# Weight 1 is prepared inside the attention stage, and the probabilities move into the third weight slot

## What was changed

`prob` and `prob_tr` move into the memory of the third window slot (`RING + 2 * WIN_BYTES` on), so that the raw weight 2, which lands there, is loaded after the last x write. The raw weight 1 is loaded at unit 2 instead of 12, its sums, high and low parts are made inside the units, and its four stores to DRAM are made there too. The parts of x for the first super and its last sum move from the end of the stage into units 11 to 15. GpSimd makes the denominators of a unit ahead of its value sums. q and k are fetched two units ahead instead of three. ScalarE's `weight_high(2)` moves from the end of quad 0 to the place ahead of it.

```diff
@@ -163,12 +163,11 @@
                 return t
 
         low, high = Room(MID + MID_BYTES, CSUM), Room(CSUM + 2 * GS + 2 * 4 * T, limit - base)
-
-        sums = Room(CSUM + GS, CSUM + 2 * GS)
+        third = Room(RING + 2 * WIN_BYTES, RING + 3 * WIN_BYTES)
         COLS = 2 * SLOTS + 4
         PROBS = 2 * SLOTS * KW
         qk = [high.tile(f"qk{i}", [P, 2, S]) for i in range(3)]
-        prob = []
+        prob = [third.tile(f"prob{i}", [P, PROBS + 4]) for i in range(3)]
         qk_down = high.tile("qk_down", [P, 2, SD])
         x_down = high.tile("x_down", [P, SD])
         band = high.tile("band", [P, 140], BF16)
@@ -180,17 +179,15 @@
 
         prob_tl = [low.tile(f"prob_tl{i}", [KW, 2, TURNED * P]) for i in range(2)]
         REST = HALF + 2 * SD
-        prob_tr = [sums.tile(f"prob_tr{i}", [HALF, 2, REST]) for i in range(2)]
+        prob_tr = [third.tile(f"prob_tr{i}", [HALF, 2, REST]) for i in range(2)]
         ident = low.tile("ident", [P, P])
         ident_b = low.tile("ident_b", [P, P], BF16)
-        zeros_b = high.tile("zeros_b", [P, 512], BF16)
+        zeros_b = low.tile("zeros_b", [P, 512], BF16)
         row_max = low.tile("row_max", [P, COLS])
         neg_max = low.tile("neg_max", [P, 4])
         row_sum = low.tile("row_sum", [P, COLS])
         row_den = low.tile("row_den", [P, COLS])
         row_inv = low.tile("row_inv", [P, COLS])
-        for i in range(3):
-            prob.append(low.tile(f"prob{i}", [P, PROBS + 4]))
 
         two_banks = [ctx.enter_context(nc.psum_tensor(f"banks{i}", [P, 1024], F32)) for i in range(4)]
         bank = [two_banks[i // 2][:, i % 2 * 512:i % 2 * 512 + 512] for i in range(8)]
@@ -384,14 +381,14 @@
 
             def kept_in_ready(n):
 
-                if n < 1:
-                    sp.wait_ge(s_early, 16 * 8)
+                if n < 2:
+                    sp.wait_ge(s_early, 16 * 12)
                 else:
-                    sp.wait_ge(s_kept[n % 3], 16 * len(range(n % 3 + (3 if n % 3 < 1 else 0), n + 1, 3)))
+                    sp.wait_ge(s_kept[n % 3], 16 * len(range(n % 3 + (3 if n % 3 < 2 else 0), n + 1, 3)))
 
             def kept_mid_ready(n):
                 if n < 1:
-                    sp.wait_ge(s_early, 16 * 8)
+                    sp.wait_ge(s_early, 16 * 12)
                 else:
                     sp.wait_ge(s_keptm[n % 3], 16 * len(range(n % 3 + (3 if n % 3 < 1 else 0), n + 1, 3)))
 
@@ -485,8 +482,8 @@
             load_qk(1)
             load_qk(2)
             for u in range(UNITS):
-                if u + 3 < UNITS:
-                    load_qk(u + 3)
+                if 3 <= u + 2 < UNITS:
+                    load_qk(u + 2)
                 load_v(u)
                 if u + 1 < UNITS:
                     load_v_four(u + 1)
@@ -494,23 +491,24 @@
                     load_raw(0)
                 if u == 1:
                     load_raw_mid(0)
-                if 6 <= u < 10:
-                    keep_early(kept_in[0], flat_f32(win[0][:, :, :, :, :]), s_wlo, 1, u - 6)
-                if 10 <= u < 12:
-                    keep_early(kept_mid[0], flat_f32(mid[0][:, :, :, :]), s_mlo, 1, 2 * (u - 10))
-                    keep_early(kept_mid[0], flat_f32(mid[0][:, :, :, :]), s_mlo, 1, 2 * (u - 10) + 1)
-                if u == 12:
+                if u == 2:
                     load_raw(1)
-                if u == 14:
-                    load_raw(2)
+                if 5 <= u < 9:
+                    keep_early(kept_in[0], flat_f32(win[0][:, :, :, :, :]), s_wlo, 1, u - 5)
+                if 9 <= u < 13:
+                    keep_early(kept_in[1], flat_f32(win[1][:, :, :, :, :]), s_wlo, 2, u - 9)
+                if 13 <= u < 15:
+                    keep_early(kept_mid[0], flat_f32(mid[0][:, :, :, :]), s_mlo, 1, 2 * (u - 13))
+                    keep_early(kept_mid[0], flat_f32(mid[0][:, :, :, :]), s_mlo, 1, 2 * (u - 13) + 1)
 
             sp.wait_ge(s_x, UNITS)
+            load_raw(2)
             for n in range(N1):
                 if 3 <= n + 2 < Q1:
                     load_raw(n + 2)
                 elif Q1 <= n + 2 < N1:
                     load_win(n + 2)
-                if 1 <= n + 1 < Q1:
+                if 2 <= n + 1 < Q1:
                     keep_win(n + 1)
                 if 1 <= n < Q1:
                     keep_mid(n)
@@ -605,7 +603,7 @@
                 pool.wait_ge(s_b, BLOCKS * (n - 2))
                 for old in ([n - 3] if n - 3 < Q1 else []) + [kept]:
                     if old < 1:
-                        pool.wait_ge(s_early, 16 * 8)
+                        pool.wait_ge(s_early, 16 * 12)
                     else:
                         pool.wait_ge(s_keptm[old % 3], 16 * len(range(old % 3 + (3 if old % 3 < 1 else 0), old + 1, 3)))
                 pool.dma_start(flat_f32(mid[n % 3][:, :, :, :]), kept_mid[kept]).then_inc(s_mid[n % 3], 16)
@@ -645,8 +643,8 @@
 
             for t in range(UNITS + 1):
                 if t > 0:
+                    denominators(t - 1)
                     value_sums(t - 1)
-                    denominators(t - 1)
                     normalise(t - 1)
                 if t == 2:
                     weight_sums(0)
@@ -654,12 +652,14 @@
                     weight_low(0)
                 if t == 5:
                     plain_low(0)
+                if t == 6:
+                    weight_sums(1)
+                if t == 8:
+                    weight_low(1)
                 if t == 10:
                     x_sums(0)
-                if t == UNITS:
+                if t == 13:
                     x_last_sum(0)
-            weight_sums(1)
-            weight_low(1)
             weight_sums(2)
             weight_low(2)
             for n in range(N1):
@@ -1125,8 +1125,6 @@
                     x_high(s, 5)
                 tanh(n, C21)
                 tanh(n, C12)
-                if n == 0:
-                    weight_high(2)
                 if n + 1 < Q1:
                     plain_high(n + 1)
                 if n == N1 - 1:
@@ -1147,13 +1145,20 @@
                 if t == 3:
                     weight_high(0)
                     plain_high(0)
-                if t == 13:
+                if t == 7:
+                    weight_high(1)
+                if t == 11:
                     x_high(0, 1)
                     x_high(0, 7)
-                if t == UNITS:
+                if t == 12:
                     x_high(0, 6)
                     x_high(0, 2)
+                if t == 13:
                     x_high(0, 5)
+                if t == 14:
+                    x_high(0, 4)
+                if t == 15:
+                    x_high(0, 3)
                 if t == UNITS:
                     copy_c(0, C11)
                 if 1 <= t <= UNITS:
@@ -1161,9 +1166,7 @@
                     copy_local(t - 1, 1)
                 if t == UNITS:
                     copy_c(0, C22)
-                    x_high(0, 4)
-                    x_high(0, 3)
-                    weight_high(1)
+            weight_high(2)
             first_quad(0, skip=2)
             for n in range(1, N1):
                 first_quad(n)
@@ -1321,18 +1324,22 @@
                     inverses(t - 1)
                 if t + 1 < UNITS:
                     averages(t + 1)
-                if t == 13:
+                if t == 11:
                     x_low(0, 1)
                     x_low(0, 7)
+                if t == 12:
+                    x_low(0, 6)
+                    x_low(0, 2)
+                if t == 13:
+                    x_low(0, 5)
+                if t == 14:
+                    x_low(0, 4)
+                if t == 15:
+                    x_low(0, 3)
                 if t < UNITS:
                     local_sum(t)
-                if t == UNITS:
-                    x_low(0, 6)
                 if t >= 2:
                     write_x(t - 2)
-
-            x_low(0, 2)
-            x_low(0, 5)
 
             def add_c(n, i):
 
@@ -1411,9 +1418,7 @@
                 if last:
                     x_low(s, 2)
 
-            x_low(0, 4)
             write_x(UNITS - 1)
-            x_low(0, 3)
             for n in range(N1):
                 first_quad(n)
             add_block(N1 - 2, 4)
```

## The program it belongs to

```python
def _attn_ref(q, k, v):              # 4 x 8 heads, 576 positions, 64 wide
    factor = 4
    # q_d, k_d, v_d: means of 4 positions; softmax attention on them
    out_d = sm_attn(q_d, k_d, v_d)
    out_up = np.repeat(out_d, factor, axis=2)
    mask = np.abs(pos[:, None] - pos[None, :]) < factor
    scores = np.where(mask, scale * np.matmul(q, k.transpose(0, 1, 3, 2)), -1000000000.0)
    # softmax of the scores, then
    out_local = np.matmul(attn, v)
    return (out_up + out_local).astype(np.float32)

def _moe_ref(x, w_in, w_out):        # 2304 tokens, 512 -> 2048 -> 512
    h = x @ w_in
    g = h - np.tanh(h)
    return (g @ w_out).astype(np.float32)

def _moe2_ref(x, w_gate, w_val, w_out):   # 512 -> 1536 -> 512
    gate = 1.0 / (1.0 + np.exp(-(x @ w_gate)))
    val = x @ w_val
    return (gate * val @ w_out).astype(np.float32)

# attention, then both in turn; x = attention out as (B*S, H*D)
```

## Where the time went without the edit

| | before |
|---|---|
| time, median of three | 949.2 us (948.9 to 951.32) |
| profiled execution | 949.2 us, span 947.1 us |
| PE busy | 901.8 us (95%) |
| DVE busy | 577.1 us (61%) |
| ACT busy | 387.3 us (41%) |
| POOL busy | 300.5 us (32%) |
| chain that ended last | PE 79%, POOL 9%, DVE 3%, DMA 3% |

### One profiled run, no edit

The page is one execution under the profiler, slowest core; times in us unless marked ns, Lnnn a source line. Parts: engine busy times, 40 slices in busy tenths (PEclk is TensorE's granted clock), DMA queues, the critical chain, the costliest instruction groups (busy, mean ns, idle before and its releaser), DMA issues.

```text
span 947.1 us, 15642 instructions
## 1 busy us (share of the span) xinstructions
PE 901.8 (95%) x6056; PEld 844.4 (89%) x6056; DVE 577.1 (61%) x901; ACT 387.3 (41%) x750; POOL 300.5 (32%) x251
## 2 busy tenths in 40 slices
PE   7877787999999999999998999999999999999997
PEld 5766577989999999999998999999999999999996
DVE  8777745666876566866668555556544456544445
ACT  4765645443533234433334544444322234222221
POOL 5978677674102000111015555741200001000000
PEclk8898969999999999999999999999999999999999
DMA  9677628667746464645421567679775555575411
GB/s 259 170 217 218 168 77 306 222 237 261 275 153 227 147 228 151 221 158 211 165 92 45 217 262 279 274 292 365 282 285 208 217 214 214 212 279 201 199 45 67
DMA packets 46089, 197.01 MB, mean 208 GB/s; under 512 B 3936, under 2 KB 15552, under 8 KB 33216
## 3 DMA queue, kind: packets, MB, share of 16 engines
q1 hardware_dynamic: 41984, 166.66, 48.9%
q0 software_dynamic: 4032, 29.36, 8.3%
HBM read 139.90 MB, written 56.10 MB: 207 GB/s over the span
## 4 chain that ended last, share of the span: by engine, by line
PE 79%; POOL 9%; DVE 3%; DMA 3%; issue 3%; ACT 2%; SPq 0%; POOLq 0%; DVEq 0%; ACTq 0%
PE banks L787 43%; PE banks L855 18%; PE banks L971 16%; DMA v_four<-in_v_dram 2%; POOL v_four L554 1%; POOL win L595 1%; POOL prob L561 1%; POOL mid L601 1%; POOL v_down L558 1%; ACT win L1035 1%; PE banks L765 1%; DMA qk<-in_k_dram 1%; POOL prob_d L561 1%; DVE x_op L1297 1%; PE banks L742 0%
## 5 line engine op out<-in xcount | busy, mean ns | idle before, releaser
L787 PE MATMUL banks<-x_op,pair 128*128 128x384 f32 x1512 | 278.5, 336 | 1.7 <-DVE cg_sum L1457 1.7
L787 PEld LDWEIGHTS banks<-x_op,pair 128*128 128x128 f32 x1512 | 266.7, 189 | 9.7 <-DVE cg_sum L1457 2.1
L855 PE MATMUL banks<-g_parts,mid 128*128 128x384 f32 x1152 | 228.4, 337 | 7.3 <-DVE x_all L1377 5.3
L855 PEld LDWEIGHTS banks<-g_parts,mid 128*128 128x128 f32 x1152 | 203.0, 189 | 10.2 <-DVE x_all L1377 7.3
L787 PE MATMUL banks<-x_op,win 128*128 128x384 f32 x1008 | 206.7, 342 | 4.3 <-ACT c_sum L1071 4.3
L787 PEld LDWEIGHTS banks<-x_op,win 128*128 128x128 f32 x1008 | 182.3, 193 | 5.5 <-ACT c_sum L1071 3.8
L971 PE MATMUL banks<-wout,p_parts 128*128 128x512 f32 x648 | 163.6, 393 | 1.7 <-issue 1.7
L1377 DVE TENSOR_TENSOR x_all<-banks,x_all 128x384 f32<-128x384 f32 x168 | 93.0, 555 | 83.3 <-PE banks L855 82.9
L971 PEld LDWEIGHTS banks<-wout,p_parts 128*128 128x128 f32 x648 | 120.3, 188 | 22.6 <-issue 2.1
L1482 DVE TENSOR_TENSOR x_all<-banks,x_all 128x512 f32<-128x512 f32 x90 | 62.1, 690 | 113.4 <-PE banks L971 113.4
L617 POOL DMA_DIRECT2D wout<-kept_out x12 | 6.4, 537 | 211.4 <-PE banks L971 211.4
(11 more groups left out here) (93 smaller groups left out, 1008.8 us busy)
## 6 DMA issues: line engine op xcount, KB each, us to landing
pair<-kept_pair SPq DMA_DIRECT2D x24, 1792.0 KB, 10.8
win<-kept_in SPq DMA_DIRECT2D x16, 1792.0 KB, 7.4
kept_pair<-pair SPq DMA_DIRECT2D x12, 1792.0 KB, 11.8
mid<-kept_mid POOLq DMA_DIRECT2D x16, 1024.0 KB, 5.1
kept_in<-win SPq DMA_DIRECT2D x7, 1792.0 KB, 6.8
wout<-kept_out POOLq DMA_DIRECT2D x12, 1024.0 KB, 11.7
kept_mid<-mid SPq DMA_DIRECT2D x7, 1024.0 KB, 7.0
kept_out<-wout SPq DMA_DIRECT2D x6, 1024.0 KB, 14.6
```

What stands on the lines that cost most here:

```text
L787: mm = pe.matmul(bk[:, 0:T], weights[:, w, p - 1, kk, :], x_op[:, p - 1, x, kk, :], start=(first and kk == 0 and a == 0), stop=(last and k ...
L855: mm = pe.matmul(bk[:, 0:T], w[:, wp, f, m * P:(m + 1) * P], g[:, gp, 2 * f + t, :], start=(f == 0 and a == 0), stop=(f == 1 and a == 2))
```

## Measured

New time over old: 1.0093, so slower.

The changed kernel takes 959.66 us (median of 6, 955.46 to 961.14) against 950.26 us for the kernel before in the same comparison (946.9 to 955.5). The ratio is 1.0093, 95% interval 1.007 to 1.0115: it is slower by some 9 us. The profiled execution took 958.83 us, span 956.8 us, which is 9.7 us more than the span before.

What follows compares the result with a forecast made beforehand. TensorE, nearly full from about 160 us on, was taken to set the end; the change could move only the attention stage and its junction with the first MLP. 949.2 + 3 + 3 = 955.2, predicted as 955 us, range 946 to 963.

Steps and rivals of the forecast that it cites:

- the junction: Between attention stage and first MLP: 10 us added, 3.9 and 3 us saved, so 3 us slower.
- the attention stage: GpSimd gets 7.7 + 2 us of work, 5 to 6 us hidden or won back: 3 to 4 us slower.
- everything behind the junction: After the junction of attention stage and first MLP: only slides, with TensorE nearly full from about 160 us on.
- the new order: Attention units: denominators ahead of value sums, so GpSimd no longer waits some 0.4 us per unit for the reciprocal.
- hold TensorE for about 10 us: From the last x write: load 4.3, four sums 3.7, rounding 1.7, copy 0.5 us, while TensorE stands.
- the missing rounding of weight 1: Ahead of ScalarE's last copy of turned probabilities: TensorE's 3.9 us wait goes, 3.9 us saved.
- 3 of the 3.4 us wait in quad 1: TensorE's wait for a c_sum copy behind ScalarE's rounding of weight 2: about 3 of 3.4 us saved.
- The weight: Weight 1 inside the attention units: its sums and low part give GpSimd 3.7 + 4.0 us more work.
- The x parts of the first super: Late attention units: VectorE gets five x parts; no size was given.
- The later fetch of q and k: Attention stage: later query loads could cost a little more; SyncE is held up less by early q and k loads.
- The other side: GpSimd's order saves say 0.5 us in 15 units, junction stall partly offset, kernel at 945 us; chance of faster 0.25.

## Looking back

### Why the prediction was right, and where its sizes were off

The forecast was 955 us (946 to 963), slower, as 949.2 + 3 us at the junction of the attention stage and the first MLP + 3 us in the attention stage. Measured were 959.66 us, 9.4 more than the kernel before at 950.26. The way was right, the mechanism at the junction was right, and everything behind the junction only slid, as forecast (790.3 and 790.4 us from the first block on). The sizes were not. In one profiled execution of each kernel, the junction cost 1.3 us with all that it gave back, where 3 were forecast, and the stage 8.4 us, where 3 to 4 were. The errors are of opposite signs, and they partly cancel in the total.

The largest single cause, by what its reversal gives back, is the late weight 2: with it loaded in time the kernel took 953.11 us, 6.6 less. The second is the preparation of x inside the attention units: without it the kernel took 955.24 us, 4.4 less. Two savings of the change stand against them, the new order on GpSimd (3.3 us) and the rounding of weight 1 taken out of the last step (3.4 us in the traces), so the two add up to more than the 9.4 us lost. No kernel with both reversed was run.

**The main cause, at the junction.** Product 5 is the fifth of the seven products of the first quad, and the last x write is VectorE's last instruction of the attention stage. The forecast said that ScalarE, by rounding weight 2 ahead of the copy that product 5 needs, would hold TensorE for about 10 us from the last x write, through a load, four sums, the rounding and the copy. It is so: product 5 starts 10.0 us after the last x write (140.58 to 150.60) where it started 0.5 us after it before, with one wait of 10.4 us. With the rounding put back behind the tanh of quad 0, product 5 starts 0.5 us after the x write again, but TensorE meets the late weight one quad later in a wait of 6.3 us, and the kernel took 957.56 us, ratio 1.0072 (1.0045 to 1.01), 2.1 less and not clear of the noise. With the rounding left in place but the probabilities in memory of their own, so that weight 2 can be loaded and summed in time, the wait is 2.45 us and the kernel takes 953.11 us, ratio 1.0023 (0.9998 to 1.0049), against 959.66 and 1.0093 (1.007 to 1.0115). So the cause of the largest loss is shown: the probabilities occupy the slot of weight 2, its load starts after the last x write, and a rounding that needs it stands in ScalarE's queue ahead of work that does not. Of the two, the late load is what the time goes by; the place in the queue settles only where the wait falls.

**What the junction gave back.** The forecast took off 3.9 us for the missing rounding of weight 1 and 3 of the 3.4 us wait in quad 1. The first came as 3.4 us (from the x write of unit 14 to the last, 12.07 us before and 8.65 after). Of the second only 1.9 us came (the wait is 1.50 instead of 3.44 us), but the matmuls around it ran at a higher granted clock: 30 of them in 7.10 instead of 8.01 us, 18 in 3.41 instead of 4.97 us, 2.5 us together, which the forecast did not have. From the last x write to the first block the kernel lost 4.7 us (25.82 instead of 21.15), and with the 3.4 us taken off 1.3, where 3 were forecast.

**The term that was mis-sized: the attention stage.** It was put at 3 to 4 us, as 9.7 us of new GpSimd work (weight 1 and the last x sum) of which 5 to 6 would be hidden or won back by the new order. That subtraction gives 3.7 to 4.7, and the total then took 3. The x write of unit 14, the last but one of the stage, came 8.4 us later. The named terms were wrong both ways:

- The weight was given nearly the whole price and has nearly none in the time. With all of weight 1 taken out of the units and prepared at the end as before, the kernel took 959.25 us, ratio 1.0089, no change. In the traces it costs about 3 us in the middle units, and having its rounding out of the last step saves 1.2 us; why the rest doesn't show in the time is open.
- The x parts of the first super (the rounded high part and the low part of each sum of x) had a clause and no price, and of all the pieces in the stage their reversal gave back most: put back where they were before, the kernel took 955.24 us, ratio 1.0047 (1.0025 to 1.0069), 4.4 us less than the changed kernel. How they cost it is read from the changed kernel's trace, not isolated by a run. In VectorE's queue each stands ahead of the row sum of its unit and of an x write. At step 13 the row sum starts at 111.08, though the exponentials that it sums were ready at 106.0 and VectorE had nothing else from 107.2 on; the x write behind it starts at 111.87, and TensorE waits 2.6 us for that write. With the parts back, TensorE's waits for x writes fell from 5.2 us to 1.2.
- The new order, denominators ahead of value sums, does gain: without it the changed kernel took 962.96 us, ratio 1.0145 (1.0116 to 1.0173), 3.3 us more by the medians, and VectorE waits 19.9 us for denominators instead of 2.1.
- The later fetch of q and k, named as a small risk, cost nothing that was measured: three units ahead again, 959.33 us. The waits for these loads did shrink with it, TensorE's from 4.2 to 1.7 us and VectorE's from 14.3 to 1.7, and TensorE's waits for GpSimd's probabilities grew from 8.5 to 13.2.

**What stays open.** With weight 1, the x parts and the fetch all as before, and only the late weight 2, its early rounding and the new order of GpSimd kept, the kernel took 955.89 us, ratio 1.0071 (1.0043 to 1.01), with a junction 4.9 us longer than before; some 2 to 3 us beyond the junction have no name, and the uncertainty is as large. In that kernel the new order did not shorten the stage, so its gain is shown in the changed kernel alone. With the fetch and the x parts reversed together the ratio was 1.0059 (1.0036 to 1.0082), with the x parts alone 1.0047, which tells nothing apart. So the stage's growth of 8.4 us, itself read from single traces, is explained only in part.

**The other side.** Faster, at 945 us, by a gain of 0.5 us in each unit, did not come: the order's gain is 3.3 us in all, the x parts, which the late units took on, cost 4.4, and the late weight 2 was not offset.

### What to carry to other kernels

Before an operation is put earlier in an engine's queue, ask when its operands will be there, not how long it takes: 1.7 us of rounding cost 10 us of TensorE because its weight was loaded late. When memory is reused so that a load can start only at the end of a stage, price the wait for it wherever it falls: moving the rounding behind the work that does not need it brought 2.1 us, within the noise, and loading the weight in time brought 6.6. And price what is added to the queue of the engine whose result the other engines need next: the x parts in front of row sums cost 4.4 us here, a larger preparation on GpSimd nothing that was measured.

### What the hardware showed beyond that

A wait of TensorE is paid for again by the matmuls behind it. With the rounding of weight 2 moved behind quad 0's tanh, the 30 matmuls from product 5 on ran at a granted clock of 1.00 and took 5.46 us; then TensorE waited 6.3 us in quad 1, and the next 18 ran at 0.54 and took 5.8 us. In the changed kernel the wait of 10.4 us lay in front of the 30, which ran at 0.75, part of the time at the lower level of 1.2 GHz, and took 7.10 us, and the next 18 ran at 1.00 in 3.4 us. So the clock cost 1.6 us behind the early wait and 2.4 us behind the later, shorter one, and the wait of 10.4 us early was only 3.0 us dearer at the first block than that of 6.3 us late. A short wait can be dear as well: with weight 2 loaded in time, the 18 matmuls of quad 1 stood behind a wait of 2.2 us, ran at 0.65 and took 4.98 us, where in the changed kernel they stood behind one of 1.5 us.

VectorE's low part of an x part took 0.96 us at 118.30 and 2.51 us at 108.64, where GpSimd's 1.82 us sum over `x_all` ran beside it from 108.52. No run isolated this.
